# Seven products of halves in place of eight: Strassen's scheme for the experts' first product

### What does this kernel compute?

```
# q, k, v: (2, 8, 576, 64); all in float32; 1152 tokens, 512 columns
x = local_attention(q, k, v) + pooled_attention(q, k, v)     # -> (1152, 512)
h = x @ moe_w_in                                             # 512 x 2048
x = (s * max(h, 0)**2 + b) @ moe_w_out                       # 2048 x 512
p = domain_probs / (domain_probs.sum(-1, keepdims=True) + 1e-9)
out = 0
for e in range(4):
    h = max(x @ w1[e], 0)                                    # 512 x 1024
    out += p[:, e:e+1] * (h @ w2[e])                         # 1024 x 512
```

### What does the change do?

The experts' first product takes w1 and x in halves: w1 by halves of its 512 rows and of its 1024 columns, x by halves of its 512 columns and of the tokens. Four quarters of h are made from seven products (Strassen's scheme in Winograd's form) where the plain way takes eight. A round does this for one pair of 128-column blocks of w1 and 288 columns of each token half; there are eight rounds an expert. The sums of quarters of w1 (S1 to S4) are formed on GpSimd and those of x (T1 to T4, once) on VectorE, and each form is split into high part and rest. Some products accumulate on others in the banks; ScalarE copies M1 and M5 out, and VectorE puts together the rest of h, which is kept whole in SBUF. The second product then goes by rows of 128 tokens over all eight blocks, with the same number and size of matmuls as before.

The weights are laid out on the host accordingly, and rows that span two runs of tokens are stored by two transfers. The diff, cut to its core:

```diff
+ROUND_BANKS = ((6, 7, 4, 5), (0, 1, 2, 3))
+ROWS = TOKENS // P
+ROW_ORDER = (0, 1, 5, 2, 3, 4, 6, 7, 8)
...
+PAIR_HIGH_IN, W2_HIGH_IN = (2, 4), (3, 5, 6, 7)
...
+            def load_pair(pair):
+                if pair:
+                    e.wait_ge(pair_low, 2 * pair - 1)
+                e.dma_start(a_raw[:, :, :, :], w1_d[pair // PAIRS, pair % PAIRS]).then_inc(ld_raw, 16)
+            def load_w2(expert):
+                e.dma_start(w2_raw[:, :, :], w2_d[expert]).then_inc(ld_second, 16)
+            last = MLP_STEPS - F_BLOCKS
+            e.wait_ge(o_done, last + 2 * CHUNK_BLOCKS)
+            load_pair(0)
+            load_pair(1)
+            e.wait_ge(o_done, last + 3 * CHUNK_BLOCKS)
+            load_w2(0)
+            load_pair(2)
+            load_pair(3)
+            for expert in range(1, EXPERTS):
+                load_pair(PAIRS * expert)
+                load_pair(PAIRS * expert + 1)
+                e.wait_ge(row_done, ROWS * expert)
+                load_w2(expert)
+                load_pair(PAIRS * expert + 2)
+                load_pair(PAIRS * expert + 3)
...
+            def seventh(u, a, b, which, start=True):
+                i, c = round_of(u)
+                weights = a_form[pair_slot(PAIRS * (u // ROUNDS) + i)]
+                forms, form = b
+                for k in range(KB // 2):
+                    parts = [forms[:, form, part, k, COLS * c:COLS * (c + 1)] for part in (HI, LO)]
+                    passes = split_passes(weights[:, HI, a, k, :], weights[:, LO, a, k, :], *parts)
+                    for j, (w, m) in enumerate(passes):
+                        mm = e.matmul(bank_of(u, which), w, m, start=start and k == 0 and j == 0,
+                                      stop=k == KB // 2 - 1 and j == 2, skip_group_check=True)
+                mm.then_inc(product_done, 1)
+            def wait_pair(u, what):
+                i, c = round_of(u)
+                if c == 0:
+                    e.wait_ge(pair_low, 2 * (PAIRS * (u // ROUNDS) + i) + what)
+            def products_1_6(u):
+                wait_pair(u, 1)
+                if u == 0:
+                    e.wait_ge(b_low, 6)
+                    e.wait_ge(t_low, 8)
+                    e.wait_ge(x_summed, WINS * UNITS)
+                elif u == 1:
+                    e.wait_ge(x2_act, 5)
+                elif u == 2:
+                    e.wait_ge(b_low, 9)
+                if u >= 2:
+                    e.wait_ge(c11_made, u - 1)
+                seventh(u, A11, (b_form, B11), 0)
+                wait_pair(u, 2)
+                if u == 1:
+                    e.wait_ge(x2_act, 6)
+                elif u == 2:
+                    e.wait_ge(t_low_dve, 4)
+                if u >= 2:
+                    e.wait_ge(u3_made, u - 1)
+                seventh(u, S2, (t_form, T2), 1)
+            def products_5_2(u):
+                if u == 1:
+                    e.wait_ge(x2_dve, 5)
+                if u >= 2:
+                    e.wait_ge(c12_made, u - 1)
+                if u % ROUNDS == 0 and u:
+                    e.wait_ge(acc_done, ROWS * (u // ROUNDS))
+                seventh(u, S1, (t_form, T1), 2)
+                e.wait_ge(m1_copied, u + 1)
+                seventh(u, A12, (b_form, B21), 0, start=False)
+            def products_7_3_4(u):
+                e.wait_ge(u2_made, u + 1)
+                seventh(u, S3, (t_form, T3), 1, start=False)
+                e.wait_ge(m5_copied, u + 1)
+                seventh(u, S4, (b_form, B22), 2, start=False)
+                if u == 1:
+                    e.wait_ge(x2_dve, 6)
+                if u >= 2:
+                    e.wait_ge(c21_made, u - 1)
+                seventh(u, A22, (t_form, T4), 3)
+            def expert_rows(expert, q):
+                n = ROWS * expert + q
+                bank = banks[:, 4 + q % 2, :]
+                e.wait_ge(e_lo_made, n + 1)
+                if q < 2:
+                    e.wait_ge(c21_made if q else c12_made, ROUNDS * expert + ROUNDS - 1)
+                else:
+                    e.wait_ge(acc_done, n - 1)
+                for f in range(E_BLOCKS):
+                    if q == 0:
+                        e.wait_ge(w2_low, E_BLOCKS * expert + f + 1)
+                    for j, (a, w) in enumerate(split_passes(eg_hi[n % 2], eg_lo[n % 2], w2_hi, w2_lo)):
+                        mm = e.matmul(bank, a[:, f, :], w[:, f, :], start=(f == 0 and j == 0),
+                                      stop=(f == E_BLOCKS - 1 and j == 2))
+                mm.then_inc(row_done, 1)
...
+            products_1_6(0)
+            mlp_down(MLP_STEPS - 2)
+            products_5_2(0)
+            mlp_down(MLP_STEPS - 1)
+            products_7_3_4(0)
+            for expert in range(EXPERTS):
+                for u in range(max(ROUNDS * expert, 1), ROUNDS * (expert + 1)):
+                    products_1_6(u)
+                    products_5_2(u)
+                    products_7_3_4(u)
+                for q in range(ROWS):
+                    expert_rows(expert, q)
...
+            def t_highs(tile, first, count):
+                for i in range(first, first + count):
+                    form = (T1, T3, T2, T4)[i]
+                    e.wait_ge(t_made, 4 * tile + i + 1)
+                    e.activation(of_tile(t_form, form, HI, tile), of_tile(t_full, form, LO, tile), ACT.Copy).then_inc(t_high, 1)
+            def pair_highs(pair):
+                slot = pair_slot(pair)
+                e.wait_ge(s_made, 4 * (pair + 1))
+                e.activation(a_form[slot][:, HI, A11:A22 + 1], a_raw[:, A11:A22 + 1], ACT.Copy).then_inc(pair_high, 1)
+                e.activation(a_form[slot][:, HI, S1:S4 + 1], a_full[slot][:, LO, S1:S4 + 1], ACT.Copy).then_inc(pair_high, 1)
+            def w2_highs(expert, first):
+                e.wait_ge(ld_second, 16 * (expert + 1))
+                for f in range(first, first + 2):
+                    e.activation(w2_hi[:, f, :], w2_raw[:, f, :], ACT.Copy).then_inc(w2_high, 1)
...
+            def copy_m1(u):
+                e.wait_ge(product_done, 7 * u + 1)
+                if u:
+                    e.wait_ge(u3_made, u)
+                e.activation(m1_sum[:, :], bank_of(u, 0), ACT.Copy).then_inc(m1_copied, 1)
+            def copy_m5(u):
+                e.wait_ge(product_done, 7 * u + 3)
+                if u:
+                    e.wait_ge(c22_made, u)
+                e.activation(m5_sum[:, :], bank_of(u, 2), ACT.Copy).then_inc(m5_copied, 1)
+            def make_c11(u):
+                e.wait_ge(product_done, 7 * u + 4)
+                if u and u % ROUNDS == 0:
+                    e.wait_ge(e_lo_made, ROWS * (u // ROUNDS))
+                e.activation(h_part(u, 0, 0), bank_of(u, 0), ACT.Copy).then_inc(c11_made, 1)
+            def expert_high(expert, q):
+                n = ROWS * expert + q
+                if q == 0:
+                    e.wait_ge(c21_made, ROUNDS * expert + ROUNDS - 1)
+                    e.wait_ge(c11_made, ROUNDS * expert + ROUNDS - 1)
+                elif q == 3:
+                    e.wait_ge(c21_made, ROUNDS * (expert + 1))
+                    e.wait_ge(c11_made, ROUNDS * (expert + 1))
+                if n >= 2:
+                    e.wait_ge(row_done, n - 1)
+                e.activation(eg_hi[n % 2][:, :, :], h_rows(q), ACT.Relu).then_inc(e_hi_made, 1)
...
+            copy_m1(0)
+            copy_m5(0)
+            make_c11(0)
+            copy_tile(TILES - 1)
+            b_highs(TILES - 1)
+            t_highs(TILES - 1, 0, 2)
+            copy_m1(1)
+            t_highs(TILES - 1, 2, 2)
+            copy_m5(1)
+            make_c11(1)
+            for expert in range(EXPERTS):
+                for idx in range(0 if expert else 2, ROUNDS):
+                    u = ROUNDS * expert + idx
+                    copy_m1(u)
+                    if idx == ROUNDS - 1:
+                        expert_high(expert, 0)
+                    copy_m5(u)
+                    if idx == ROUNDS - 1:
+                        expert_high(expert, 1)
+                    make_c11(u)
+                    if idx in PAIR_HIGH_IN:
+                        pair_highs(PAIRS * expert + 2 + PAIR_HIGH_IN.index(idx))
+                    if idx in W2_HIGH_IN:
+                        w2_highs(expert, 2 * W2_HIGH_IN.index(idx))
+                for q in range(ROWS):
+                    if q < 2 and expert + 1 < EXPERTS:
+                        pair_highs(PAIRS * (expert + 1) + q)
+                    if q + 2 < ROWS:
+                        expert_high(expert, q + 2)
...
+            def make_t(tile):
+                b11, b12, b21, b22 = (x2_half(tile, rows, half) for rows, half in product(range(2), range(2)))
+                t1, t2, t3, t4 = (of_tile(t_full, form, LO, tile) for form in (T1, T2, T3, T4))
+                if tile == 0:
+                    e.wait_ge(pooled_out, UNITS)
+                    e.wait_ge(x_summed, WINS * UNITS)
+                e.wait_ge(x2_act, 2 * tile + 2)
```

(246 more changed lines are left out.)

127 lines of the change are left out of this document (55 added, 72 removed).

### What does the profiler show before the change?

How to read it: one execution, slowest core, us unless ns; L and a number is a source line. 1 busy time by engine, 2 the same in 40 slices (tenths; PEclk the granted TensorE clock), 3 DMA queues, 4 the chain that set the end, 5 groups by cost and what they waited for, 6 DMA issues and landing times.

```text
span 662.1 us, 10464 instructions
## 1 busy us (share of the span) xinstructions
PE 646.2 (98%) x4556; PEld 599.9 (91%) x4556; DVE 197.1 (30%) x369; ACT 190.2 (29%) x392; POOL 141.5 (21%) x127
## 2 busy tenths in 40 slices
PE   4799999999999999999999999999999999999998
PEld 3699999999999999999999999999999999999996
DVE  6465653534332223121212121212121212121212
ACT  3766454343332353122211122211122211111110
POOL 4575560010000362233310133310122320000000
PEclk9899999999999999999999999999999999999999
DMA  9694410000003333000033000033000000000001
GB/s 292 250 308 146 92 37 24 26 30 1 2 0 128 128 128 127 1 1 0 1 128 127 1 1 0 1 128 124 4 1 0 1 1 0 1 25 23 24 26 48
DMA packets 8576, 39.47 MB, mean 60 GB/s; under 512 B 1084, under 2 KB 1212, under 8 KB 5444
## 3 DMA queue, kind: packets, MB, share of 16 engines
q1 hardware_dynamic: 8388, 38.70, 17.1%
q10 hardware_dynamic: 144, 0.12, 0.1%
HBM read 36.45 MB, written 2.36 MB: 59 GB/s over the span
## 4 chain that ended last, share of the span: by engine, by line
PE 95%; DVE 2%; ACT 1%; DMA 1%; issue 0%; SPq 0%; DVEq 0%; ACTq 0%
PE banks L557 46%; PE banks L600 30%; PE banks L577 14%; PE banks L475 1%; PE banks L488 1%; PE banks L526 1%; PE banks L538 1%; PE banks L497 1%; PE banks L504 1%; DMA q_in<-q_dram 1%; DVE x L910 0%; DVE x L924 0%; PE banks L513 0%; ACT g_hi L816 0%; DVE banks L934 0%
## 5 line engine op out<-in xcount | busy, mean ns | idle before, releaser
L557 PE MATMUL banks<-x,w_hi 128*128 128x384 f32 x1152 | 299.3, 341 | 3.9 <-DVE x L910 3.5
L557 PEld LDWEIGHTS banks<-x,w_hi 128*128 128x128 f32 x1152 | 210.8, 189 | 13.5 <-issue 4.5
L557 PE MATMUL banks<-x,w_lo 128*128 128x384 f32 x576 | 196.1, 340 | 0.0
L1068 POOL TENSOR_TENSOR w_lo<-w_raw,w_hi 128x512 fp32r<-128x512 f32 x86 | 110.5, 1290 | 348.9 <-ACT w_hi L698 348.6
L1016 DVE SCALAR_TENSOR_TENSOR g_lo<-banks,g_hi 128x384 fp32r<-128x384 f32 x96 | 53.6, 558 | 322.4 <-ACT g_hi L834 322.4
L834 ACT ACTIVATE g_hi<-banks 128x384 fp32r<-128x384 f32 x96 | 47.3, 492 | 324.9 <-PE banks L557 322.5
L600 PE MATMUL banks<-w_lo,g_hi 128*128 128x512 f32 x288 | 114.0, 396 | 0.0
L600 PE MATMUL banks<-w_hi,g_hi 128*128 128x512 f32 x288 | 113.7, 395 | 0.0
L600 PE MATMUL banks<-w_hi,g_lo 128*128 128x512 f32 x288 | 111.9, 388 | 0.0
L557 PEld LDWEIGHTS banks<-x,w_lo 128*128 128x128 f32 x576 | 108.7, 189 | 0.0
L600 PEld LDWEIGHTS banks<-w_hi,g_lo 128*128 128x128 f32 x288 | 54.1, 188 | 12.9
(11 more groups left out here) (76 smaller groups left out, 313.2 us busy)
## 6 DMA issues: line engine op xcount, KB each, us to landing
w_raw<-w_dram SPq DMA_DIRECT2D x16, 1024.0 KB
w_raw<-w_in_dram SPq DMA_DIRECT2D x3, 1024.0 KB
w_raw<-w_out_dram SPq DMA_DIRECT2D x3, 1024.0 KB
v_buf<-vwin_dram SPq DMA_DIRECT2D x12, 216.0 KB
q_in<-q_dram SPq DMA_DIRECT2D x6, 384.0 KB, 5.8
out_dram<-acc SPq DMA_DIRECT2D x9, 256.0 KB, 2.0
v_tok<-vtok_dram SPq DMA_DIRECT2D x1, 1280.0 KB, 8.6
k_all<-k_dram SPq DMA_DIRECT2D x3, 396.0 KB, 4.9
```

Source lines behind the costliest of these rows:

```text
L557: mm = e.matmul(h, a[:, fb, P * k:P * (k + 1)], m, start=(k == 0 and j == 0), stop=(k == KB - 1 and j == 2))
L1068: e.tensor_tensor(w_lo[i][:, fb, :], w_raw[i][:, fb, :], w_hi[i][:, fb, :].bitcast(F32), ALU.subtract).then_inc(w_lo_pool, 1)
```

### How fast was the old version?

| | |
|---|---|
| median of 3 runs | 664.55 us (664.54 to 666.46) |
| profiled execution | 664.37 us, its span 662.1 us |
| TensorE busy | 646.2 us (98%), 4556 matmuls |
| VectorE, ScalarE, GpSimd busy | 197.1, 190.2, 141.5 us |
| chain that ended last | 95% TensorE: L557 46%, L600 30%, L577 14% |
| granted clock of TensorE | 0.997 of full speed over the span |

### What happened to the run time?

The kernel now needs 0.58% less time.

The kernel became slightly faster: 660.97 us, median of 4 runs (660.24 to 661.82), against 664.54 us (663.78 to 666.46); the ratio is 0.9942, interval 0.9925 to 0.996. The span of the profiled execution is 658.5 us (662.1 before). The forecast was 648 us.

The account below looks back on a forecast made before the run. The prediction took TensorE to bound the experts' stage: 664.5 us, less 21 for the first product, plus 4.5 for the three borders and the start, gave 648 us. It gave no range; break-even was 0.153 us a matmul.

Parts of the forecast that it names:

- TensorE bounds the stage: Experts' stage: TensorE is never idle there, while VectorE and GpSimd wait; a step of 21 matmuls takes 4.22 us.
- the seven products shorten it by their columns: Experts' first product: 1152 matmuls of 384 columns (205 us) become 1344 of 288 (184 us), 21 us less.
- the slope between 384 and 512 columns: First product's matmuls: 0.43 ns a column, taken down from 0.178 us at 384 columns to 0.137 us at 288.
- the weight load might be the floor: Rival, first product: loads set 0.178 us a matmul, so 1344 take 239 us, kernel about 702 us; no chance given.
- the second product stays as it was: Experts' second product: the 864 matmuls of 512 columns stay, at 0.2325 us each.
- The start of the stage: Start of the experts' stage: forming the last tile's sums costs 1 to 2 us.
- the term of the borders: Three borders between experts: ScalarE, waiting for the next expert's second pair, holds back the fourth row's activations, about 1 us each.
- It fits: Added work off the path, per expert: some 39 us on GpSimd against 46 us of rounds and 50 us of rows.

### Why was the prediction wrong in size?

The change made the kernel faster, as forecast, but by 3.6 us and not by 16.5. The main cause: ScalarE works in order, and at each of the three borders between experts it made the high part of a row that TensorE needed next only behind the split of the next expert's weights. TensorE lost about 7.4 us at each border (22.25 us in all), where the prediction had put 1 us. With nothing but ScalarE's order at the borders turned, so that the rows' high parts no longer wait behind the next expert's weights, the kernel took 639.04 us, 22 us less than the change.

The account by spans, changed kernel less the kernel before (658.5 - 662.1 = -3.6 us):

| | before | after | difference, us |
|---|---|---|---|
| first product, 1152 matmuls of 384 columns or 1344 of 288 | 202.6 | 178.2 | -24.4 |
| second product, 864 of 512 columns, without the borders' losses | 200.6 | 195.9 | -4.7 |
| the first expert's rounds, beyond undisturbed ones | | | +2.4 |
| losses at three borders | | | +22.2 |
| later start of the stage and longer tail | | | +0.8 |

(Before: twelve matmuls of a step from 251.47 to 253.58 us, so 2.11 us, times 96; the rest of the stage's 403.2 us is the second product. After: four times eight rounds of 44.55 us in all, and four times the 48.98 us of rows measured with ScalarE's order turned. The first expert's rounds: 302.97 - 251.91, less 4.16 us of the layer before that stand among them, less 44.55.)

- That TensorE bounds the stage, and that the seven products shorten it by their columns: right, and too cautious. By the slope between 384 and 512 columns, 288 columns were put at 0.137 us; they take 0.1326. The saving there is 24.4 us where 21 were forecast.
- That the weight load might be the floor, which was the strongest way to a slower kernel (by its own terms about 703 us, where it says 702): not so at this size. A load's record shows 188 ns at 288 columns as at 384, yet matmuls start every 133 ns; the record's length is no bound.
- That the second product stays as it was: it got 4.7 us shorter, 0.227 us a matmul in place of 0.232. Nothing was run to say why. Together with the first product's extra 3.4 us this is luck: without these 8 us, by the same sums, the forecast of 648 us would have missed by 21 us and not by 13, and the kernel would have been slower than before.
- The start of the stage, put at 1 to 2 us for forming the last tile's sums: right in the path, and 2.4 us. Of these 1.73 are one wait of TensorE for a ScalarE copy, which waited for a VectorE sum that stood behind the last tile's four sums. Three of those four took 1.24 to 1.38 us while GpSimd worked beside VectorE; the first tile's took 0.55 us each. No run tested that.
- The step that failed is the term of the borders, "about 1 us at each of three". It named the right wait (ScalarE held by the next expert's second pair), gave no working for its 1 us, and put two more things at nothing. Three parts add to 7.4 us a border. First, the wait alone: with GpSimd kept from colliding, TensorE still stood idle for 2.95 us and row 3 (the fourth row) began 3.1 us late, some 0.3 us of it from holding GpSimd back. Second, the collision, which the prediction did not have: a VectorE operation of 1.23 us took 3.4 us in two rows of every border because a GpSimd operation was under way. With it row 3 began 5.0 us late on average, 1.9 us more. Of the two, by the timeline, the one in row 3 counts: VectorE started that row's rest as soon as ScalarE's high part was there (320.86 and 320.83 us at the first border), so the 1.2 us that row 2 came late only shortened the wait ahead of row 3. The kernel in which GpSimd waits for VectorE there took 650.93 us, 10 us less, the shorter spells of half clock included. Third, the clock: a wait of 3.3 to 3.5 us was followed by some 3.5 to 5.7 us at 1.2 GHz; the prediction had no such term. With 14 matmuls that nobody reads put into that wait and everything else as in the change the kernel took 653.62 us, 7.4 us less, or 2.5 us a border.
- "It fits" compared sums: 39 us of GpSimd work against 96 us of rounds and rows. GpSimd indeed was far from full (240.2 us busy of 658.5). What counted was when its results came, which engine stood in line behind them, and what its operations held up while they ran.

The Trainium skill's page "SBUF — State Buffer", section "SBUF: two separate sides", says that VectorE and GpSimd share a pair of ports as an exclusive lock: between a VectorE operation with two SBUF inputs and a GpSimd operation that reads SBUF, the one that starts first keeps the pair for its whole instruction and the other waits. The trace agrees: VectorE's rest, with two SBUF inputs, began 0.04 us after GpSimd's operation and ended 1.08 us after that one's end. The Trainium skill's page "TensorE: Matmul & The Clock Gate", section "HAM oscillation — how this bites in real kernels", describes streams of matmuls that return to half clock after waits. The trace agrees: the granted clock was 0.50 behind a wait of 3.46 us, and 1.00 when the wait was filled.

### What carries over to other kernels?

Fewer columns on a bound TensorE are worth what they take, but the helpers must then be checked at the stage borders: for each engine that works in order, look at what it does just ahead of the operation TensorE needs next, and put work for the next stage behind it. Price a VectorE operation on two SBUF operands together with the GpSimd operation that may be running, not alone. A wait of some 3 us can cost TensorE more than its length, since half clock may follow (here behind five of the six waits of 2.94 to 3.52 us); a border that looks 1 us late is worth an early try with the order turned.

### What did the runs show of the hardware that was not expected?

- VectorE's operation on two SBUF inputs, 1.23 us alone, took 3.39 to 3.44 us behind a GpSimd operation of 2.4 us; the hold lasts to about that operation's end.
- After 3.46 us of idle time TensorE ran at 1.2 GHz for about 5.7 us (matmuls of 512 columns 0.427 us apart); after 1.08 us it didn't. After 2.94 to 2.95 us it did at two borders, for about 3.5 us, and did not at the third.
- Matmuls of 288 columns with a weight load each start every 0.1326 us, with load records of 188 ns.
